# Layer 1's up-products as seven block products for eight, two chunks at a time, with its down-products in a stage of their own

### What does this kernel compute?

```python
attn_out = _attn_ref(q, k, v)          # (4, 8, 576, 64): blockwise causal attention, blocks of 64
x = attn_out.transpose(0, 2, 1, 3).reshape(2304, 512)
# layer 1: w_in 512 x 2048, w_out 2048 x 512
h = x @ w_in
sp = np.where(h > 20.0, h, np.log1p(np.exp(np.minimum(h, 20.0))))
x = (h * np.tanh(sp)) @ w_out
# layer 2: w_gate and w_val 512 x 1536, w_out2 1536 x 512
rms = np.sqrt(np.mean(x * x, axis=-1, keepdims=True) + 1e-06)
xn = x / rms * rms_g
g = xn @ w_gate
return ((g * (1.0 / (1.0 + np.exp(-g)))) * (xn @ w_val)) @ w_out2
```

### What was edited?

Layer 1 takes the form of layer 2: three phases of two chunks, each with 8 groups of seven block products and then a stage with all the down-products of the phase (`x2_tile`, 16 tiles of 24 matmuls, eight PSUM banks). Layer 1's weights are no longer held in SBUF; they are loaded and split in each phase, through the buffers that layer 2 uses. The result of a group goes through Mish as two instructions of 384 columns and one of 768, straight into `u`. GpSimd prepares the first phase's activations and the first groups' weights during attention. The two plain groups of layer 2 are gone, and the mean of squares for layer 2's first phase is taken in the last phase of layer 1.

```diff
-W_EARLY = 14
 WARM = 16
-J1 = F1 // 2
-SUPERS = CHUNKS // 2
-GROUPS = F2
-ALL = SUPERS * GROUPS
-PLAIN = 2
-(A11, A12, S1, S2, S3, A22, S4), (PLAIN_A21, PLAIN_A22) = range(7), (4, 5)
+PHASES = 6
+LAYER1 = 3
+G = (F1 // 2,) * LAYER1 + (F2,) * LAYER1
+TILES = (F1,) * LAYER1 + (F2,) * LAYER1
+BANKS = (8,) * LAYER1 + (6,) * LAYER1
+ALL = sum(G)
+(A11, A12, S1, S2, S3, A22, S4) = range(7)
 OUT_BANK = (0, 1, 2, 3, 6, 7)
+NORM_AT = {2: (2, 3, 4, 5, 6), 3: (4, 6, 7, 8, 9), 4: (4, 6, 7, 8, 9)}
+def first(s):
+    return sum(G[:s])
+def tiles(s):
+    return sum(TILES[:s])
...
+def evacuated(s):
+    return sum(BANKS[:s]) // 2
+def ended(s):
+    return sum(BANKS[:s])
+def phase(n):
+    s = 0
+    while n >= first(s + 1):
+        s += 1
+    return s, n - first(s)
+def mished(n, k):
+    return 3 * n + k
+def silus(n, k):
+    return 3 * ((n - first(LAYER1)) // 2) + k
...
-        w_late = sb("w_late", [P, F1 - W_EARLY, 2, D], F32R)
-        w_early = sb("w_early", [P, W_EARLY, 2, D], F32R)
-        w_in_slots = sb("w_in_slots", [P, F1, 2, D], F32R)
...
+        xr = [sb(f"xr{i}", [P, DT, N]) for i in range(2)]
+        xb0 = sb("xb0", [P, 2, DT, N], F32R)
+        xb1 = sb("xb1", [P, 2, 2, N], F32R)
+        u = sb("u", [P, F1, 2, N], at=mlp)
...
+        def weights_of(n):
+            s, l = phase(n)
+            if s < LAYER1:
+                return w_in, 2 * l
+            return (w_gate, w_val)[l % 2], l // 2 * 2
...
+            def load_wop(n):
+                need(sp, w_low1, n - 1)
+                need(sp, w_low2, n - 1)
+                need(sp, w_low_s, n - 1)
+                w, f = weights_of(n)
+                for i, slots in enumerate((slice(0, 2), slice(5, 7))):
+                    src = w[:, (f + i) * P:(f + i + 1) * P].rearrange("(t p) f -> p t f", p=P)
+                    dst = wop[n % 2][:, slots].rearrange("p s c -> p (s c)").rearrange("p (t f) -> p t f", t=DT)
+                    sp.dma_start(dst, src).then_inc(wop_in[n % 2], 16)
...
+            def first_block(i):
+                pool.wait_ge(xr_in[i], 32)
+                x, t = operand(i), slice(2 * i, 4)
+                high(x[:, 0], xr[i][:, t], op_high)
+                pool.wait_ge(op_high, i + 1)
+                low(x[:, 1], xr[i][:, t], x[:, 0], op_low)
...
+            for g in range(PAIRS):
+                if g == PAIRS - 1:
+                    weight_sums(3)
+                scale_x(g)
+                if g in (2, 3):
+                    first_weights(g - 2)
+                if g in (4, 14):
+                    weight_sums(1 + g // 14)
+                if g == 6:
+                    first_block(0)
+                if g == 9:
+                    first_block(1)
+                if g == 10:
+                    first_sums()
+                if g in (11, 12):
+                    first_operand(12 - g)
+            for n in range(4, ALL):
+                weight_sums(n)
...
+            def mish_a(n):
+                s, l = phase(n)
+                act.wait_ge(a_full, n + 1)
+                need(act, uL_done, tiles(s))
+                act.activation(u[:, 2 * l, 0], ps[:, bank_of(n, 0), 0:N], ACT.Mish).then_inc(mish_done, 1)
+            def mish_col2(n):
+                l = phase(n)[1]
+                act.wait_ge(c12_done, n + 1)
+                act.wait_ge(c22_done, n + 1)
+                act.activation(u[:, 2 * l:2 * l + 2, 1], col2[n % 2][:], ACT.Mish).then_inc(mish_done, 1)
+            def mish_b(n):
+                l = phase(n)[1]
+                act.wait_ge(b_full, n + 1)
+                act.activation(u[:, 2 * l + 1, 0], ps[:, bank_of(n, 1), 0:N], ACT.Mish).then_inc(mish_done, 1)
...
+            def evacuate_x2(s, b):
+                act.wait_ge(tile_done, ended(s) + b + 1)
+                need(act, x2_stored, 32 * s)
+                act.activation(x2sb[:, b // 4, b % 4], ps[:, b, 0:N], ACT.Copy).then_inc(o_act, 1)
...
+            def products(s, l):
+                n = first(s) + l
+                seed_u2(n)
+                if n + 1 < ALL:
                     weight_high1(n + 1)
-                if n % 2 and n - 1 >= PLAIN:
+                if s < LAYER1 and l:
+                    mish_col2(n - 1)
+                    mish_b(n - 1)
+                if s >= LAYER1 and l % 2:
                     silu_b(n - 1)
-                if PLAIN <= n + 1 < ALL:
+                if n + 1 < ALL and s >= LAYER1:
                     weight_high2(n + 1)
-                if n >= PLAIN:
-                    copy_u2(n)
-                if n % 2 and n - 1 >= PLAIN:
+                copy_u2(n)
+                if n + 1 < ALL and s < LAYER1:
+                    weight_high2(n + 1)
+                if s >= LAYER1 and l % 2:
                     silu_col2(n - 1)
-                if l in (4, 6) and s < SUPERS - 1:
-                    square(2 * s + l // 2)
-                if n >= PLAIN:
-                    copy_p5(n)
-                if n % 2 == 0 and n >= PLAIN:
+                if s in NORM_AT and l in NORM_AT[s][:2]:
+                    square(s - 2, NORM_AT[s].index(l))
+                copy_p5(n)
+                if s < LAYER1:
+                    mish_a(n)
+                elif l % 2 == 0:
                     silu_a(n)
-                if s < SUPERS - 1:
-                    if l == 7:
-                        square_high(s)
+                if s in NORM_AT and l == NORM_AT[s][2]:
+                    square_high(s - 2)
                 if 2 <= l < 5:
-                    wo_split_high(F2 * s + l - 2)
-                if l >= 10:
-                    u_high(F2 * s + l - 10)
+                    wo_split_high(s, l - 2)
+                if l >= G[s] - 2:
+                    u_high(s, l - G[s] + 2)
...
-            def up(s, c, f, par, weights, last):
-                if weights:
-                    pe.wait_ge(w_split, f + 1)
-                if f == 0:
-                    pe.wait_ge(xH_done, c + 1)
-                    pe.wait_ge(xL_done, c + 1)
-                if f % 2 == 0:
-                    need(pe, g_done, s // 2 - 1 if isinstance(s, int) else J1 * c + f // 2 - 1)
-                if weights and f in (0, 2):
-                    pe.wait_ge(exp_done, 4 * PAIRS - (f == 0))
-                if f in (3, 11) and last:
-                    pe.wait_ge(ms_eps, f // 8 + 1)
-                w = slot_of(F1 + f).rearrange("p e (t f) -> p e t f", t=DT)
-                for n, (t, (a, b)) in enumerate((t, ab_) for t in range(DT) for ab_ in PASSES):
-                    mm = pe.matmul(ps[:, f % 4, 0:N], w[:, b, t], alternate(xHL[par][:, a, t]), start=n == 0,
-                                   stop=n == 11, skip_group_check=True)
-                mm.then_inc(up_done, 1)
-            def down(j, c, f, weights):
-                if weights:
-                    pe.wait_ge(w_split, F1 + f + 1)
-                if f == 0:
-                    if weights and c == 0:
-                        pe.wait_ge(x_last, PAIRS)
-                        pe.wait_ge(x_summed, PAIRS)
-                    else:
-                        need(pe, x2_out, c)
-                if f % 2 == 0:
-                    pe.wait_ge(gL_done, j + 1)
-                for t in range(DT):
-                    for n, (a, b) in enumerate(PASSES):
-                        mm = pe.matmul(ps[:, 4 + t, 0:N], slot_of(f)[:, b, t * P:(t + 1) * P], alternate(gHL[f // 2 % 2][:, f % 2, a]),
-                                       start=f == 0 and n == 0, stop=f == F1 - 1 and n == 2, skip_group_check=True)
-                mm.then_inc(down_done, 1)
...
-            def chunk1(c, par, first=False, last=False):
-                for j in range(J1):
-                    s = J1 * c + j
-                    for f in (2 * j, 2 * j + 1):
-                        if not first or f >= 2:
-                            up(F1 * c + f, c, f, par, first, last)
-                    if j >= 2:
-                        down_pair(s - 2, c, j - 2, first)
-                    elif not first:
-                        down_pair(s - 2, c - 1, J1 + j - 2, False)
...
+            def x2_tile(s, f, bank):
+                t = tiles(s) + f
+                c, d = bank // DT, bank % DT
                 pe.wait_ge(uL_done, t + 1)
                 pe.wait_ge(wo_low, t + 1)
                 if f == 0:
-                    n = GROUPS * s + GROUPS - 2
-                    if i >= 4:
-                        need(pe, ms_eps, min(s + 3, SUPERS + 1))
-                        need(pe, (o_act, o_dve)[i % 2], 3 * s)
-                    elif i < 2:
-                        pe.wait_ge(silu_done, silus(n // 2, i + 1))
-                    elif i == 2:
-                        pe.wait_ge(c12_done, n - PLAIN + 1)
-                    else:
-                        pe.wait_ge(u_done, silus(n // 2, 1))
+                    bank_free(s, bank)
+                for m, (a, b) in enumerate(PASSES):
+                    mm = pe.matmul(ps[:, bank, 0:N], wo[t % 3][:, b, d * P:(d + 1) * P],
```

(225 more changed lines are left out.)

777 lines of the change are left out of this document (260 added, 517 removed).

### What did one profiled run look like?

How to read it: one execution, slowest core, us unless ns; L and a number is a source line. 1 busy time by engine, 2 the same in 40 slices (tenths; PEclk the granted TensorE clock), 3 DMA queues, 4 the chain that set the end, 5 groups by cost and what they waited for, 6 DMA issues and landing times.

```text
span 983.6 us, 16525 instructions
## 1 busy us (share of the span) xinstructions
PE 965.8 (98%) x6536; PEld 885.6 (90%) x6536; DVE 518.2 (53%) x804; ACT 436.7 (44%) x778; POOL 252.1 (26%) x243
## 2 busy tenths in 40 slices
PE   8999999999999999999999999999999999999997
PEld 5777766699999999999999989999899998999986
DVE  5888888831111121111113257977768778686543
ACT  4555554522232222322224436756467665565432
POOL 4445557310000000000033015652026540155100
PEclk9999999999999999999999999999999999999999
DMA  8566765321001010010101016232162311422122
GB/s 185 149 173 163 195 167 157 97 74 33 1 33 33 33 33 1 33 33 33 45 20 54 23 32 199 81 93 69 33 204 87 118 54 55 123 82 88 31 65 65
DMA packets 136380, 79.79 MB, mean 81 GB/s; under 512 B 64240, under 2 KB 123760, under 8 KB 136304
## 3 DMA queue, kind: packets, MB, share of 16 engines
q1 hardware_dynamic: 134960, 78.18, 27.5%
q10 hardware_dynamic: 1344, 0.56, 0.2%
HBM read 64.49 MB, written 14.22 MB: 80 GB/s over the span
## 4 chain that ended last, share of the span: by engine, by line
PE 90%; DVE 6%; ACT 1%; issue 1%; DMA 1%; POOL 0%; ACTq 0%; SPq 0%; DVEq 0%; POOLq 0%
PE ps L1407 19%; PE ps L1352 19%; PE ps L1371 19%; PE ps L1512 14%; PE ps L1322 4%; PE ps L1315 4%; PE ps L1309 4%; PE ps L1297 2%; PE ps L1329 1%; DVE wHL L1029 1%; PE ps L1557 1%; DVE wHL L1035 1%; ACT wHL L660 1%; PE ps L1305 1%; PE ps L1277 1%
## 5 line engine op out<-in xcount | busy, mean ns | idle before, releaser
L980 DVE TENSOR_TENSOR gHL<-g_raw,gHL 128x768 fp32r<-128x768 f32 x48 | 47.2, 983 | 300.6 <-ACT gHL L678 300.6
L1352 PE MATMUL ps<-xHL,w_in_slots 128*128 128x384 f32 x1152 | 195.8, 327 | 0.3
L1352 PEld LDWEIGHTS ps<-xHL,w_in_slots 128*128 128x128 f32 x1152 | 188.3, 189 | 1.0 <-DVE ms L986 0.9
L1371 PE MATMUL ps<-gHL,w_early 128*128 128x384 f32 x1008 | 170.5, 326 | 0.0
L1371 PEld LDWEIGHTS ps<-gHL,w_early 128*128 128x128 f32 x1008 | 164.9, 189 | 0.0
L1407 PE MATMUL ps<-xt,wHL 128*128 128x384 f32 x816 | 144.3, 326 | 0.0
L1512 PE MATMUL ps<-wo,uHL 128*128 128x512 f32 x648 | 140.8, 379 | 0.0
L1512 PEld LDWEIGHTS ps<-wo,uHL 128*128 128x128 f32 x648 | 122.5, 189 | 16.8
L1407 PE MATMUL ps<-xb,wHL 128*128 128x384 f32 x708 | 131.1, 331 | 4.7 <-DVE xb L1018 2.3
L1407 PEld LDWEIGHTS ps<-xt,wHL 128*128 128x128 f32 x816 | 134.4, 189 | 0.1
L1407 PEld LDWEIGHTS ps<-xb,wHL 128*128 128x128 f32 x708 | 118.4, 192 | 8.2 <-DVE col L1138 4.7
(11 more groups left out here) (139 smaller groups left out, 1218.8 us busy)
## 6 DMA issues: line engine op xcount, KB each, us to landing
wop<-in_moe_w_gate SPq DMA_DIRECT2D x36, 256.0 KB, 3.2
wop<-in_moe_w_val SPq DMA_DIRECT2D x36, 256.0 KB, 3.3
wo_raw<-in_moe_w_out SPq DMA_DIRECT2D x36, 256.0 KB, 3.2
xraw<-x_scratch SPq DMA_DIRECT2D x12, 384.0 KB, 4.0
x_scratch<-x2sb SPq DMA_DIRECT2D x6, 768.0 KB, 3.3
xr<-x_scratch SPq DMA_DIRECT2D x6, 768.0 KB, 6.7
out_x<-osb SPq DMA_DIRECT2D x17, 256.0 KB, 3.8
raw_q<-in_q SPq DMA_DIRECT2D x32, 128.0 KB, 3.2
```

The lines of the kernel that those rows point to most:

```text
L980: dve.tensor_tensor(gHL[j % 2][:, :, 1], g_raw[j % 2][:], gHL[j % 2][:, :, 0].bitcast(F32), ALU.subtract).then_inc(gL_done, 1)
L1352: mm = pe.matmul(ps[:, f % 4, 0:N], w[:, b, t], alternate(xHL[par][:, a, t]), start=n == 0, stop=n == 11, skip_group_check=True)
L1371: mm = pe.matmul(ps[:, 4 + t, 0:N], slot_of(f)[:, b, t * P:(t + 1) * P], alternate(gHL[f // 2 % 2][:, f % 2, a]), start=f == 0 and n == 0, ...
```

### What were the times without the change?

| what | value |
|---|---|
| median of 3 runs | 986.48 us (982.45 to 986.67) |
| profiled execution, its own time | 985.47 us |
| profiled execution, span of instructions | 983.6 us |
| TensorE busy | 965.8 us (98%) |
| TensorE weight loads busy | 885.6 us (90%) |
| VectorE busy | 518.2 us (53%) |
| ScalarE busy | 436.7 us (44%) |
| GpSimd busy | 252.1 us (26%) |
| granted TensorE clock, mean | 0.995 |
| chain that ended last, TensorE's share | 90% |

### What was predicted before the run?

TensorE was taken to bound both layers: from attention's end at 206.9, 351.0 less 2.0, then 83, 129.81, 130.37 and 49.67 gave 948.8 us; 4 of waits made the span 953, and 3 more the median 956, range 950 to 966.

### What happened to the run time?

Faster: a run takes 2.5% less time than it did.

The kernel with the change takes 959.98 us, the median of 4 runs (958.64 to 963.49), against 986.04 us for the kernel before in the same comparison. The ratio is 0.9748, with a 95% interval of 0.9713 to 0.9784: faster by 26 us. The forecast was 956 us, in a range of 950 to 966.

A forecast was written before the change was run, and what follows sets the result against it.

The forecast's parts named there:

- the number of matmuls: Both layers: time follows the matmul count; 144 fewer in layer 1 give 23.4 us, 12 in layer 2's plain groups 2 us.
- the passage between the layers: From layer 1 into layer 2's first phase: a third gain, from some 11 us of waiting in the kernel before.
- The rate: TensorE in both layers: 0.1625 us per matmul of 384 columns, from a run of 24 taking 3.90 us.
- The other engines keep up: Layer 1's groups: ScalarE, the engine to watch, needs 5.2 us against TensorE's 6.8, leaving 1 to 2 us after waits.
- the 4 us of waits: Added to 948.8 us for the group pipeline's start behind attention, passages between phases and two squares in layer 1's groups.
- Layer 2's first groups: Layer 2's first phase: 12 groups of 42 matmuls need 81.9 us, about 83 with small waits.
- The 11 us: Layer 2's first-phase groups, kernel before: part of 96.25 us taken as waiting for weights, sums and streamed loads.
- The strongest way to slower: Layer 1's 24 groups wait some 1.5 us each, phase ends and start 6 each: about 1,012 us; slower given 0.02.

### Why was the prediction right?

**What was said.** TensorE bounds both layers, so the time follows the number of matmuls: 156 fewer, at 0.1625 us, 25.4 us; the passage between the layers gets shorter; some 4 us come back in waits; 956 us.

**The main cause is the number of matmuls, and it is shown from both sides.** With 144 matmuls put back into the changed kernel (one block product of each group done twice), the time went from 960.0 to 981.4 us. With as many taken out of the kernel before, and nothing else changed, it went from 985.2 to 963.7. A phase of layer 1 without other waits grew by 7.81 us for 48 matmuls, 7.80 by the sum.

The traces hold 6536 matmuls before and 6382 after, 154 fewer: 144 by seven products for eight in layer 1 and 12 by the end of the two plain groups of layer 2, less 2 that the changed kernel adds only to fill a bank. At 0.1625 us that is 25.0 us, and from the end of attention to the last phase's outputs the chain is also 25.0 us shorter: 727.0 us before (206.91 to 933.93), 702.0 after (206.71 to 908.74). That the two agree is chance. The kernel before did 24 of its up-products' matmuls inside attention, the changed kernel 12, and yet attention ended at 206.91 us and at 206.71, almost the same. The 24 in the kernel before (start us, us, what):

```profile
200.77 1.95 PE ps L1352 x12
...
204.22 1.95 PE ps L1352 x12
```

| stretch of the chain | matmuls of 384 columns fewer | shorter by the sum | shorter as measured |
|---|---|---|---|
| end of attention to layer 2's first product | 106 | 17.2 us | 16.4 us |
| from there to layer 2's first outputs | 36 | 5.9 us | 9.3 us |
| layer 2's two full phases | 0 | 0 | -0.6 us (longer) |

So 142 fewer matmuls, 23.1 us, stand behind the 25.0, and the other 1.9 us are the net of waits. Of the 25.9 by which the span fell, 0.2 lie before this stretch and 0.7 behind it.

**The rate.** 0.1625 us for 384 columns, read from a run of 24 in the chain, held in every unbroken run at a granted clock of 1.00: 324 matmuls of the groups took 52.65 us. The Trainium skill, in "TensorE: Matmul & The Clock Gate", section "Back-to-back issue gap", gives N / 2.4 + 2.5 ns for a single matmul by itself at full clock, which for 384 columns is 162.5 ns; the unbroken runs here agree. For 512 columns they show 43.38 us for 201, 215.8 ns each; the same formula gives 215.8. The section says that in a stream the formula gives too much at 512 columns, and gives about 131 ns there; that does not hold in this kernel.

**The other engines keep up.** ScalarE's work in a group was forecast as 5.2 us against TensorE's 6.8. The trace has 1.26, 0.62, 0.84 and five of 0.47 to 0.49, which is 5.1. With nearly all preparation of the streamed weights of layer 1 left out (29.6 us less of ScalarE, 53.6 of VectorE and 72.2 of GpSimd over the span), the second phase took 117.29 us against 117.28, and the whole kernel 959.3 us. The first phase's groups took 51.06 us against 52.15, and the third phase 117.99 against 119.76. So preparing the weights three times over costs 1.1 us at the start and 1.8 in the third phase, where it meets the squares for layer 2's mean, and nothing in the second. The loads themselves, 16.8 MB more from HBM, were not taken away by themselves; in the groups of the second phase the chain is one unbroken run of matmuls beside them.

**Where the 4 us of waits are.** Of layer 1's 354.3 us, 2160 matmuls less 12 are 349.0. The rest is 5.2 us: about 1.1 at the start behind attention, where the chain runs through the loads and the preparation of weights; 1.8 in the groups of the third phase, where the squares of ScalarE (two, 1.48 us each) and of VectorE (1.42 in the chain) stand ahead of the copies and additions that TensorE waits for; 0.65 for the four matmuls of the mean and 0.3 for the two filling ones, and small waits. The forecast had 4 for the start, the passages between the phases and the squares. The squares were not taken away by themselves; the 1.8 us went when the preparation beside them did.

**What was wrong in the sum.** Layer 2's first groups were put at 83 us; the stretch took 86.95. Its 504 matmuls are 81.9 us and the four of the mean 0.65, which the 83 covers. But the stretch ends where the outputs have begun: it holds 15 output matmuls, 3.24 us in the trace, that the sum left out; some 1.2 us are waits. The 3.9 us by which the stretch is longer than 83 are the largest part of the 4.9 between the forecast span of 953 us (952.8 before rounding) and the measured 957.7. Layer 1 took 1.2 more than forecast and the two full phases 0.7; the end took 0.7 less and attention 0.2 less. The timed median stood 2.3 us above the span and not 3, so the median missed by 4.0.

The same slip, and two more, made the passage too dear. The groups before their first outputs took 96.25 us in the kernel before, and 11 us of that was called waiting for weights, sums and loads. The chain of that kernel shows what else lies in it:

```profile
577.54 5.85 PE ps L1407 x24
583.39 3.90 PE ps L1371 x24
587.29 3.91 PE ps L1407 x24
```

The middle line is 24 down-products of layer 1. With these 3.9 us, the 15 output matmuls (3.24) and the mean (0.65), 504 + 12 matmuls of groups being 83.9, the work is 91.6 and the rest 4.6 us. Nor is all of that waiting. The first line is 24 matmuls in 5.85 us and not in 3.90: the granted clock over it was 0.71, so for part of it TensorE ran at the lower of its two levels, 1.2 GHz, after it had been busy for 3.81 of the 6.10 us before and idle for 2.29 in one piece. That costs 1.95 us and leaves 2.7 of waiting. In the changed kernel TensorE comes out of layer 1 without such a gap and starts layer 2 with 366 matmuls in 59.73 us, at a granted clock of 1.00. So the passage did become shorter beside the work: by the gap of 2.3 us and by 3.5 of the 4.6 behind it. Layer 1's groups and phase ends wait 4.2 us in the changed kernel, where layer 1 waited 1.1 before that gap in the kernel before; with the 0.6 of the full phases this leaves the net of 1.9.

The 11 us were not a term of the sum, which was built up from counts; in it only the missing 3.24 us stand, and the range of 950 to 966 covered them.

**How near the other side was.** The strongest way to slower was that the order of waits in a group would not close, at 1.5 us per group. It closes. With ScalarE's 1.27 us part done twice more per group, every group of the second phase took 8.05 us, and the kernel 992.9 us, slower than the 986.5 of the kernel before, in one run of each. Less the 2.56 us of the two repeats, the round from TensorE through ScalarE and back is 5.5 us, an estimate, against TensorE's 6.83, so about 1.3 us are to spare. With the part done once more, the kernel took 968.3 us and most groups kept 6.83 us; the one that grew most, to 8.27, waited for the load and the sums of the weights. Both of these are single runs. They leave no doubt on the 33.4 us by which the span grew with two repeats. Of the 8.8 us with one, 6.5 lie in layer 1's phases, and only that one group was taken apart.

### What carries over to other kernels?

Where one engine is busy for 98% of a stage, price a change by its count of instructions on that engine at the rate of an unbroken run in the chain, and check the others only for whether their loop closes. The loop to check is not an engine's busy sum, but the round through the engines that ends in the wait; here it was 5.5 us where ScalarE's sum was 5.1, and doubling one link shows its room. When a stretch of a trace is compared with a count of work, list all that was issued between its two ends, also what belongs to the stage before and the stage behind. Look at the granted clock there too: here 1.95 us of what looked like waiting was TensorE at its lower level. And when a total agrees with a count, compare stretch by stretch before believing it; here 12 of the 154 matmuls gave nothing that the traces show, and 1.9 us came from elsewhere.

### What did the hardware show beside this?

Of VectorE's three splits of 512-column tiles of the down-weights in the second phase's groups, with two operands in SBUF, one took 1.26 us in the changed kernel (at 342.53) and two took 0.68 (at 349.36 and 356.18). GpSimd was summing weights beside the first and stood idle beside the other two. With GpSimd's sums cut to a column all three took 0.68. The line of that kernel, for the same tiles in the same stretch (323 to 376 us), beside the mean of 874 ns in the changed kernel:

```profile
L1039 DVE TENSOR_TENSOR wo<-wo_raw,wo 128x512 fp32r<-128x512 f32 x3 | 2.0, 682 | 0.0
```

GpSimd's own sums of 256 columns took 0.73 us each in the quickest case and up to 1.33 us beside VectorE's splits. VectorE's additions out of PSUM took 557 to 559 ns in both. This agrees with the Trainium skill, "GPSIMD Engine Reference", section "Key points": it says that GpSimd shares its SBUF interfaces with VectorE and contends with instructions that have two SBUF inputs. In this stretch it cost no time: the second phase took 117.28 us with the sums and 117.29 without.

The end of attention moved from run to run: 206.71, 206.91, 207.68, 207.82, 207.92, 209.80 and 210.88 us in seven traces of kernels that differ little before that point. In the one at 209.80, with one product of each group done twice, the repeat of the first group's stands before that point (about 1 us); the rest was not looked into. A difference of a microsecond or two between single traces is therefore read from the stretch that the edit touches, and not from the span.
